# Attention, routed experts and an output stage in one program: value products two row blocks behind, rows in two buffers, the output stage in the same block

## What was changed

In attention the product of a row block with v comes two row blocks behind its turn, and the normalization of a finished head (`finish`) two steps later. At the start the clip of f is VectorE's second operation, and the logarithm and the square of the expert embedding stand ahead of the first copy of q on ScalarE. In routing, the second buffer of the gathered rows is also the target of the squares; the first gathers take their indices from `token_at` itself; VectorE scales the softmax shift before it makes the low parts of the weights. In the experts the rows are gathered into two buffers in turn, the loops of GpSimd and TensorE are written out for two tiles, and the low parts of h of the last tile are made by VectorE. The output stage gives its programs to the one block that all stages now share, and has waits of its own on the last tile. The rest of the output stage is moved by one level of indentation.

```diff
@@ -90,13 +90,15 @@
...
+        d.x_whole, d.h_whole, d.down_done, d.y_copied = sem("m_x_whole"), sem("m_h_whole"), sem("down_done"), sem("y_copied")
         d.x_done, d.squared, d.const_ready = sem("x_done"), sem("squared"), sem("const_ready")
-        d.x_stored, d.tails_moved, d.rows_loaded = sem("x_stored"), sem("tails_moved"), sem("rows_loaded")
+        d.x_stored, d.tails_moved = sem("x_stored"), sem("tails_moved")
+        d.rows_loaded = [sem(f"rows_loaded{i}") for i in range(2)]
-        d.rows = keep("rows", [P, d.DM])
+        d.rows = keep("rows", [P, 2, d.DM])
@@ -140,37 +142,42 @@
-                    expert.tensor(pe)
-        output(nc, d, sem)
+        finish = output(nc, d, sem)
...
+        with nc.Block() as block:
+            @block.sync
+            def _(sp):
+                attend.sync(sp)
+                route.sync(sp)
+                expert.sync(sp)
+                finish.sync(sp)
+
...
@@ -246,7 +253,7 @@
         en_pairs = sb("en_pairs", [P, HB // 2, 2 * E])
         emb_sb = sb("emb_sb", [E, DM])
         emb_n = sb("emb_n", [E, DM])
-        junk = sb("square_junk", [P, DM])
+        junk = d.rows[:, 1, :]
         tau_sb = sb("tau_sb", [E, 1])
         en1 = sb("en1", [E, 4])
 
@@ -538,14 +545,16 @@
                         copy(k, p, u)
                     if u == 0 and p == 1 and not last:
                         keep_ven(count)
-                    if u == 1 and not first:
-                        finish(k - 1, 1 - p)
                     if u == 2 and prepare:
                         k_high(k + 2, p, count + 1)
                     if u == 3 and prepare:
                         q_low(k + 2, p)
+                    if u == 3 and not first:
+                        finish(k - 1, 1 - p)
 
             nc.vector.memset(zeros[:, :], 0.0).then_inc(zeros_ready, 1)
+            dve.wait_ge(f_loaded, 16)
+            nc.vector.tensor_scalar(logf[:, :], logf[:, :], 0.0001, 1.0, ALU.max, ALU.min).then_inc(clip_done, 1)
             nc.vector.memset(en_pairs[:, :, :], 0.0).then_inc(zeros_ready, 1)
             nc.vector.memset(v_sb[TAIL:P, :, NB - 1, 0:D], 0.0).then_inc(zeros_ready, 1)
             nc.vector.memset(v_sb[:, :, :, W - 1:W], 1.0).then_inc(zeros_ready, 1)
@@ -555,8 +564,6 @@
             nc.vector.memset(qs[:, :, S:NB * P].bitcast(F32), 0.0).then_inc(zeros_ready, 1)
             nc.vector.memset(qa[0:D, :, S:NB * P].bitcast(F32), 0.0).then_inc(zeros_ready, 1)
             nc.vector.memset(qa[D:D + 2, :, :].bitcast(F32), 1.0).then_inc(zeros_ready, 1)
-            dve.wait_ge(f_loaded, 16)
-            nc.vector.tensor_scalar(logf[:, :], logf[:, :], 0.0001, 1.0, ALU.max, ALU.min).then_inc(clip_done, 1)
             dve.wait_ge(log_done, 1)
             dve.wait_ge(zeros_ready, 1)
             nc.vector.tensor_tensor_scan(cum[:, :], logf[:, :], zeros[:, :], 0.0, ALU.add, ALU.add
@@ -650,12 +657,12 @@
 
 
             act.sem_inc(squared, 1)
-            split_q(0, 0, 1)
             act.wait_ge(clip_done, 1)
             nc.scalar.activation(logf[:, :], logf[:, :], ACT.Ln).then_inc(log_done, 1)
             act.wait_ge(emb_loaded, 32)
             nc.scalar.activation(junk[0:E, :], emb_sb[:, :], ACT.Square, accum_out=en1[:, 0:1]
                                  ).then_inc(square_done, 1)
+            split_q(0, 0, 1)
             act.wait_ge(square_done, 1)
             nc.scalar.activation(en1[:, 1:2], en1[:, 0:1], ACT.Sqrt).then_inc(norm_done, 1)
             split_q(1, 1, 1)
@@ -764,10 +771,10 @@
                     elif not last:
                         scores(k + 1, 1 - p, u + 3 - NB, count + p)
                     transposes(k, p, u, count if p == 1 and not last else None, slot)
-                    if u > 0:
-                        value_product(k, p, u - 1, count)
+                    if u > 1:
+                        value_product(k, p, u - 2, count)
                     elif not first:
-                        value_product(k - 1, 1 - p, NB - 1, count - (1 - p))
+                        value_product(k - 1, 1 - p, u + NB - 2, count - (1 - p))
 
             pe.wait_ge(ident_ready, 2)
             pe.wait_ge(zeros_ready, 10)
@@ -790,15 +797,16 @@
                         head(i * 4 + (2 + 2 * n + p), p, i * 2 + (2 + n), n)
             head(NH - 2, 0, NH // 2, 0)
             head(NH - 1, 1, NH // 2, 0, last=True)
-            value_product(NH - 1, 1, NB - 1, NH // 2)
+            for u in range(NB - 2, NB):
+                value_product(NH - 1, 1, u, NH // 2)
 
         return Programs(sync, gpsimd, vector, scalar, tensor)
 
 
-def gather_rows(nc, d):
-
-    nc.gpsimd.indirect_dma_start(d.rows[:, :], None, d.x_dram,
-                                 bass.IndirectOffsetOnAxis(ap=d.token_now[:, :], axis=0)).then_inc(d.rows_loaded, 16)
+def gather_rows(nc, d, tokens, p):
+
+    nc.gpsimd.indirect_dma_start(d.rows[:, p, :], None, d.x_dram,
+                                 bass.IndirectOffsetOnAxis(ap=tokens, axis=0)).then_inc(d.rows_loaded[p], 16)
 
 
 def sum_logits(nc, d, first, last, heads):
@@ -927,9 +935,9 @@
 
             pool.wait_ge(token_at_ready, 1)
             pool.wait_ge(d.x_stored, 16 * d.NC)
-            nc.gpsimd.tensor_copy(d.token_now[:, :], d.token_at[:, 0:1]).then_inc(d.now_ready, 1)
-            pool.wait_ge(d.now_ready, 1)
-            gather_rows(nc, d)
+            gather_rows(nc, d, d.token_at[:, 0:1], 0)
+            pool.wait_ge(d.squared, d.NH - d.HB + d.NB + 1)
+            gather_rows(nc, d, d.token_at[:, 1:2], 1)
 
         def vector(dve):
             links = [0]
@@ -1001,16 +1009,16 @@
             for to, of in by_output_tile(d, pos[:, :], d.pos, d.odd_pos):
                 nc.vector.tensor_copy(to, of).then_inc(pos_ready, 1)
 
-            dve.wait_ge(d.pieces_split, d.QW)
-            for q in range(d.QW):
-                dve.wait_ge(d.pieces_high, d.QW + q + 1)
-                piece_low(nc.vector, d, q, *expert_piece(d, 0, 1, q))
-
             dve.wait_ge(norm_done, 1)
             link(nc.vector.tensor_scalar(norm[:, :], norm[:, :], 1e-6, None, ALU.add))
             link(nc.vector.reciprocal(norm[:, :], norm[:, :]))
             nc.vector.tensor_tensor(shift[:, :, :], shift[:, :, :], row(norm[:, :], E), ALU.mult
                                     ).then_inc(shifted, 1)
+            dve.wait_ge(d.pieces_split, d.QW)
+            for q in range(d.QW):
+                dve.wait_ge(d.pieces_high, d.QW + q + 1)
+                piece_low(nc.vector, d, q, *expert_piece(d, 0, 1, q))
+
             dve.wait_ge(exps_done, 1)
             link(nc.vector.tensor_reduce(gate[:, :], expo[:, :, :], AX.X, ALU.add))
             link(nc.vector.tensor_scalar(gate[:, :], gate[:, :], 1e-9, None, ALU.add))
@@ -1072,10 +1080,10 @@
     NT, E, KD, KF, F1, DM = d.NT, d.E, d.KD, d.KF, d.F1, d.DM
     FW = 512
     FH = F1 // FW
-    xT_done, x_hi, x_whole, x_lo = sem("m_xT_done"), sem("m_x_hi"), sem("m_x_whole"), sem("m_x_lo")
+    xT_done, x_hi, x_whole, x_lo = sem("m_xT_done"), sem("m_x_hi"), d.x_whole, sem("m_x_lo")
     up_done, relu_done, hT_done = sem("up_done"), sem("relu_done"), sem("hT_done")
-    h_hi, h_whole, h_lo = sem("m_h_hi"), sem("m_h_whole"), sem("m_h_lo")
-    down_done, y_copied, y_stored = sem("down_done"), sem("y_copied"), d.y_stored
+    h_hi, h_whole, h_lo = sem("m_h_hi"), d.h_whole, sem("m_h_lo")
+    down_done, y_copied, y_stored = d.down_done, d.y_copied, d.y_stored
     pool_passed = sem("m_pool_passed")
 
     wa_h, wa_l = (w[:, :, :].rearrange("p f n -> p (f n)") for w in (d.wa_h, d.wa_l))
@@ -1161,6 +1169,13 @@
                 at = slice(q * d.PW, (q + 1) * d.PW)
                 split(q, 2 * E + 1, 2 * E * d.QW + q, wa_h[:, at], wa_l[:, at])
 
+            for i in range(2):
+                dve.wait_ge(h_whole, 2 * (NT - 1) + i + 1)
+                dve.wait_ge(down_done, NT)
+                half = slice(i * KF // 2, (i + 1) * KF // 2)
+                nc.vector.tensor_tensor(hl[:, half, :], hT[:, half, :], hh[:, half, :].bitcast(F32),
+                                        ALU.subtract).then_inc(h_lo, 1)
+
         def gpsimd(pool):
             def x_low(t):
                 pool.wait_ge(x_whole, t + 1)
@@ -1169,14 +1184,17 @@
                 nc.gpsimd.tensor_tensor(xl[:, :, :], xT[:, :, :], xh[:, :, :].bitcast(F32), ALU.subtract
                                         ).then_inc(x_lo, 1)
 
-            def gather(t):
-
-                pool.wait_ge(d.rows_loaded, t * 16)
-                pool.wait_ge(xT_done, t)
-                nc.gpsimd.tensor_copy(d.token_now[:, :], d.token_at[:, ds(t, 1)]).then_inc(d.now_ready, 1)
-                pool.wait_ge(d.now_ready, t + 1)
-                hold(pool, pool_passed)
-                gather_rows(nc, d)
+            def gather(t, p, landed):
+
+                pool.wait_ge(xT_done, t - 1)
+                if isinstance(t, int):
+                    gather_rows(nc, d, d.token_at[:, t:t + 1], p)
+                else:
```

(221 more changed lines are left out.)

134 lines of the change are left out of this document (removed).

## What the kernel has to compute

```python
def _attn_ref(q, k, v, f):                       # q, k, v: (4, 8, 576, 64), f: (4, 8, 576)
    scores = scale * np.matmul(q, k.transpose(0, 1, 3, 2))
    cum = np.cumsum(np.log(np.clip(f, 0.0001, 1.0)), axis=-1)
    decay = cum[:, :, :, None] - cum[:, :, None, :]
    scores = np.where(causal, -1000000000.0, scores + decay)
    attn = np.exp(scores - np.max(scores, axis=-1, keepdims=True))
    attn = attn / (np.sum(attn, axis=-1, keepdims=True) + 1e-09)
    return np.matmul(attn, v)

def _moe_ref(x, expert_emb, tau, w1, w2):        # x: (2304, 512), 8 experts, w1: 512 x 1024, w2: 1024 x 512
    xn = x / (np.linalg.norm(x, axis=-1, keepdims=True) + 1e-06)
    en = expert_emb / (np.linalg.norm(expert_emb, axis=-1, keepdims=True) + 1e-06)
    logits = xn @ en.T / tau
    expert_idx = np.argmax(logits, axis=1)
    gate_w = softmax(logits)[np.arange(N), expert_idx]
    for e in range(E):
        mask = expert_idx == e
        h = np.maximum(x[mask] @ w1[e], 0.0)
        out[mask] = gate_w[mask, None] * (h @ w2[e])

def _moe2_ref(x, w1, w2, w3, w_out):             # 512 x 768 three times, 768 x 512
    h = np.maximum(np.maximum(x @ w1, x @ w2), x @ w3)
    return h @ w_out
```

## Baseline

| what | value |
|---|---|
| time before, median of 3 (lowest to highest) | 935.57 us (934.61 to 935.97) |
| the profiled execution: its time, its span | 935.02 us, 932.9 us |
| busy PE, PEld, DVE, ACT, POOL | 874.7, 777.1, 433.5, 362.7, 267.4 us |
| PE busy and granted clock in 0 to 25 us (start) | 8.96 of 25.00 us, 1.00 |
| the same in 25 to 255 us (attention) | 226.40 of 230.00 us, 0.99 |
| the same in 275 to 300 us (routing, first expert tile) | 9.18 of 25.00 us, 0.56 |
| the same in 607 to 613 us (end of the experts) | 0.65 of 6.00 us, 0.82 |
| the same in 613 to 618 us | 3.03 of 5.00 us, 0.50 |
| the same in 618 to 624.3 us | 5.90 of 6.30 us, 0.50 |
| the same in 680 to 925 us (output stage) | 243.13 of 245.00 us, 1.00 |

### Profiler output for the unedited kernel

One profiled execution on the slowest core, in us unless ns is written; L12 is line 12 of the kernel. 1 busy time (PEld: TensorE's weight loads), 2 busy tenths in 40 slices (PEclk: granted clock), 3 DMA queues, 4 the chain that ended last, 5 costly groups with the idle time before them and its releaser, 6 DMA issues. The chain is left out here.

```text
span 932.9 us, 17687 instructions
## 1 busy us (share of the span) xinstructions
PE 874.7 (94%) x5202; PEld 777.1 (83%) x5203; DVE 433.5 (46%) x924; ACT 362.7 (39%) x701; POOL 267.4 (29%) x266
## 2 busy tenths in 40 slices
PE   3999999999955999999999999969999999999997
PEld 2888888888844788888888888769999999999996
DVE  5676767676679482663889100016322221313120
ACT  3555666666672333433334443314221211212111
POOL 3322222222253554544666434331001010000000
PEclk9999999999986999999999999979999999999999
DMA  5644454546545453643666211034101010000001
GB/s 139 180 109 121 120 143 125 143 119 176 172 148 174 153 186 107 202 137 129 216 220 206 104 45 45 24 113 127 55 23 34 35 34 34 1 35 1 34 1 34
DMA packets 51135, 98.08 MB, mean 105 GB/s; under 512 B 24024, under 2 KB 24024, under 8 KB 51104
## 3 DMA queue, kind: packets, MB, share of 16 engines
q1 hardware_dynamic: 44064, 79.83, 28.9%
q0 software_dynamic: 3440, 11.27, 3.8%
q10 hardware_dynamic: 3600, 6.56, 1.9%
HBM read 79.67 MB, written 17.97 MB: 105 GB/s over the span
## 5 line engine op out<-in xcount | busy, mean ns | idle before, releaser
L745 PE MATMUL psO<-v_sb,pT 128*128 128x73 f32 (+1 forms) x960 | 120.8, 262 | 3.7 <-DVE pT L521 2.4
L745 PEld LDWEIGHTS psO<-v_sb,pT 128*128 128x128 f32 (+1 forms) x960 | 105.3, 175 | 18.4 <-issue 14.4
L1187 POOL TENSOR_TENSOR m_h_low<-hT,m_h_high 128x512 fp32r<-128x512 f32 x50 | 79.4, 1606 | 103.8 <-ACT hT L1237 103.8
L1288 PE MATMUL m_psH<-wexp,m_x_high 128*128 x400 | 104.7, 405 | 2.4 <-ACT m_x_high L1225 2.4
L839 DVE TENSOR_TENSOR wexp<-raw,wexp 128x1024 fp32r<-128x1024 f32 x60 | 97.8, 1634 | 1.9
L1288 PE MATMUL m_psY<-wexp,m_h_high 128*128 x400 | 97.5, 396 | 1.2 <-ACT m_h_high L1236 1.2
L1539 PE MATMUL o_psU<-x_high,wb_high 128*128 128x384 f32 x288 | 97.5, 338 | 0.0
L1541 PE MATMUL o_psU<-x_high,wb_low 128*128 128x384 f32 x288 | 96.3, 334 | 0.0
L1540 PE MATMUL o_psU<-x_low,wb_high 128*128 128x384 f32 x288 | 96.2, 334 | 0.0
L617 ACT ACTIVATE prob<-negs,rowmin 128x128 f32<-128x128 f32 (+4 forms) x160 | 92.1, 596 | 8.8 <-DVE rowmin L497 8.0
L1288 PEld LDWEIGHTS m_psH<-wexp,m_x_high 128*128 128x128 f32 x400 | 75.4, 193 | 17.9 <-issue 3.0
(11 more groups left out here) (179 smaller groups left out, 1588.3 us busy)
## 6 DMA issues: line engine op xcount, KB each, us to landing
raw<-in_w SPq DMA_DIRECT2D x64, 512.0 KB, 4.9
qk_raw<-in_qk SPq DMA_DIRECT2D x64, 288.0 KB, 4.2
ys_dram<-y ACTq DMA_DIRECT2D x25, 256.0 KB, 2.0
vT_sb<-in_vT SPq DMA_DIRECT2D x16, 288.0 KB, 2.9
raw<-in_wf SPq DMA_DIRECT2D x6, 768.0 KB, 4.4
v_sb<-in_v SPq DMA_DIRECT2D x32, 128.0 KB, 2.5
x_dram<-xall SPq DMA_DIRECT2D x16, 256.0 KB, 3.5
out_rows_dram<-out_rows SPq DMA_DIRECT2D x16, 256.0 KB, 2.0
```

What stands on the lines that cost most here:

```text
L745: last = nc.tensor.matmul(psO[0:m, p, u * W:(u + 1) * W], pT[u][:, j * m:(j + 1) * m], v_sb[:, p, j, :], start=(j == 0), stop=(j == u))
L1187: nc.gpsimd.tensor_tensor(hl[:, half, :], hT[:, half, :], hh[:, half, :].bitcast(F32), ALU.subtract).then_inc(h_lo, 1)
L1288: return nc.tensor.matmul(out, rows[:, c, :], cols, start=start, stop=stop)
```

## Timing with the edit

Run time went down by 2.6%.

The kernel after takes 910.91 us (median of 4 runs, 908.83 to 911.71) against 935.09 us of the kernel before run beside it: 24.2 us less, a ratio of 0.9738 with a 95% interval of 0.9718 to 0.9758.

What follows compares the result with a forecast made beforehand. TensorE was taken to bound the kernel, busy 874.7 of 932.9 us. Terms of -3.0, -2.4, -3.5, -6.8 and -2.5 were summed to -18 us, less one or two for DMA: 919.0 us, range 913.5 to 925.5.

Steps and rivals of the forecast that it cites:

- The start: Before the first score product: clip second and logarithm first let the running sum start about 3 us earlier; -3.0 us.
- Attention: Products with v wait 2.4 us in all for copied blocks; two row blocks of distance hide that; -2.4 us.
- the strongest way to a slower kernel: Moved end of a head delays the next row minimum; TensorE loses 0.6 us per head, 19 us, giving 937; slower 0.03.
- Routing and experts: First gather loses its index copy, most of ScalarE's x copy wait goes, second gather leaves GpSimd's queue earlier; together -3.5 us.
- Handover to the output stage: Without the block boundary and with earlier gathers, the first wide product comes at about 611.5, not 618.40; -6.8 us.
- The low clock behind it: Idle time on TensorE shrinks enough that some of the low clock goes too; -2.5 us.
- the one or two us taken off for DMA: Allowance against the summed gain of 18 us, one or two us, for shifted DMA traffic.

## Looking back

### Why the prediction was right in its direction and wrong in its size

Forecast were 919.0 us, between 913.5 and 925.5; measured were 910.91 us, from 935.09. The main cause of the outcome: on VectorE the end of the previous head (1.4 us) stood ahead of a row minimum and of the copy that TensorE's next product with v needs. With `finish` moved from the second to the fourth step and nothing else changed, the kernel took 923.49 against 935.49 us, half of the 24.2 us that the whole change brings. The wait was 0.41 and 0.32 us in turn in nearly all of the 32 heads, 10.3 us in all. The other half is the handover from the experts to the output stage, with the clock behind it, and the start, routing and experts. With the low parts of the last tile back on GpSimd and the output stage back in a block of its own, and the rest of the change kept, the kernel took 917.47 us: 6.6 us more than with the whole change. Some 6 us are left for the start, routing and experts (923.47 us with the two edits of attention alone, less 917.47); these are read from the two traces, and no edit of theirs was run alone.

- **The start, forecast -3.0 us: right.** It was said that the clip, moved ahead of the clears, and the logarithm ahead of the copy of q would start the sum of f 3 us earlier, and that the first product would follow. The sum started 3.27 us and the first product 3.25 us earlier.
- **Attention, forecast -2.4 us: the step that failed.** It was said that products with v wait 2.4 us in all for copied blocks, because the list of waits said so, and that placing them two row blocks behind the turn (the distance) hides that. The stage got 11.5 us shorter. The 2.4 us were the idle time that the profile could show; the product of block 2 in fact started 0.77 or 0.69 us after the turn of block 3 had started, and 0.44 us once its copy was in time, and the score product behind it came 1.44 or 1.35 us after that turn, and then 1.03: 10.3 us over the 32 heads. A further 1.2 us was a stretch of 3.4 us at clock 0.50 in the trace of before, which no edit is shown to have removed. What the list of waits did not have of the 10.3 lay inside the shown lengths of the matmuls before it. The Trainium skill states in Perfetto Trace Analysis, section Tensor Engine Instruction (MATMUL, LD_WEIGHTS), that the end that the profiler gives a matmul is worked out from its size and a delay and is not observed. The trace agrees: from 60 to 230 us PE was busy for 98.3% at 8.05 matmuls per us, and with the end of a head moved for 100% at 8.46. So a stage in which TensorE is busy for nearly all of the time (226.40 of 230.00 us before) can still be shortened without less work or a higher clock.
- **Which edit does it: wrong as well.** The distance was named as the cure and the end of a head (`finish`) was said to move into free time, and the strongest way to a slower kernel was that end, with 0.6 us lost in each head (the 19 us that this makes on 919 us give 938, not 937). It is the other way round. The end of a head moved alone gave all 12.0 us. The distance alone made the kernel 20.8 us slower (956.3 us): VectorE then stood 1.34 us in a head for the last product of the head before, and the clock fell to 0.50 five times; why it fell is open. Both together took 923.47 us, as the move alone.
- **Routing and experts, forecast -3.5 us: the sum was near, the parts were not.** The three stretches from attention's end to the last expert product changed by +0.82, -1.41 and -3.29 us, together -3.9. The x copy of the first tile came 1.4 us earlier, as said, and the wait for the low part of x fell from 1.9 to 0.2 us. Without the index copy the first turn came 4.08 us after the indices, 4.43 before. That was outweighed: the first operation on the logits took 2.17 us in place of 0.99, and in both traces it ended with GpSimd's subtraction on the weights, which it met 0.2 us after its start in one and 1.4 us after it in the other. A stretch of 3.4 us at clock 0.50, which the trace of before had among the experts and that of after hadn't, accounts for up to 1.7 us; no edit is shown to be its cause.
- **Handover to the output stage, forecast -6.8 us: near, for a reason that was half right.** 6.07 us went. The prediction named the end of the block. With the output stage back in a block of its own the kernel took 911.85 us, so the boundary alone costs about 1 us, which is within the noise. The boundary was dear because GpSimd issued its gathers at 604.88 us, and its drain at the end of the block lasted to 613.03 us. With the low parts of h of the last tile on VectorE the gathers went out 14 us before TensorE needed them. The gap from the last expert product to the first wide product was 4.68 us with the whole change, 6.65 with those low parts back on GpSimd and so late gathers, 6.36 with the block of its own, and 11.11 with both (10.75 before). The times follow this only in part: the four kernels took 910.91, 915.93, 911.85 and 917.47 us, and two of the four executions with late gathers in one block took some 5 us more than the other two, which is not explained.
- **The low clock behind it, forecast -2.5 us: 1.3 us.** The 5.9 us of wide products at half speed were gone, worth 3.0 us, but a stretch of 3.4 us at 0.50 stood near the end of the output stage of after, worth 1.7 us.

The term of attention missed by 9.1 us, the others by 0.3 to 1.2 us each. With 11.5 us in its place the sum, without the one or two us taken off for DMA, is 27.3 us less, and 24.2 were measured.

### What to carry to other kernels

A TensorE that is shown busy can still be waiting: compare the start-to-start distance of the same pair of instructions in places with and without the dependency, or matmuls per us, and not the idle column. In an engine that runs in order, put work that nobody waits for (here the normalization of a finished head) behind the copies that the next product needs; and look there before adding distance, which alone can turn a free step of that engine into a wait. Let no late gather stand before the end of a block, since GpSimd's drain holds every engine there (TensorE idled 5.66 us for it here).

### What the hardware showed that was not expected

- GpSimd's drain at the end of a block lasted 7.48 us with three gathers issued at 604.88 to 607.40 us, and 6.80 us with gathers issued at 575.00 to 577.51 us; it ended 5.6 and 5.0 us after the issue of the last one. The issue of one gather is shown as 0.95 us, and it landed 3.6 us after issue (median). The Trainium skill states in Perfetto Trace Analysis, section DMA Instruction — SWDGE (GPSIMD), that the shown end is that of writing descriptors and not of moving data; the trace agrees.
- The clock fell inside a stage that looked busy: with products with v two row blocks behind their turn and nothing else changed, PE was busy for 172.36 of 180 us in attention and never idle for more than 0.32 us at a time, and still the clock fell to 0.50 for stretches of 6.8 us, 0.92 on average. With only the end of a head moved, PE was busy for 170.00 of 170 us and the clock stayed at 1.00. That the small gaps are the cause is not shown.
